# Hash-masked attention and two expert layers: head 0 placed by engines, hash two heads ahead, f32r code sums, 512-token steps, operands at multiples of 512 bytes

### Which function is being tuned?

```python
q_bits = (np.einsum('bhsd,dk->bhsk', q, proj) > 0).astype(np.int64)
k_bits = (np.einsum('bhsd,dk->bhsk', k, proj) > 0).astype(np.int64)
q_bucket, k_bucket = (np.sum(b * powers, axis=-1) for b in (q_bits, k_bits))
mask = q_bucket[:, :, :, None] == k_bucket[:, :, None, :]
scores = np.where(mask, scale * np.matmul(q, k.transpose(0, 1, 3, 2)), -1000000000.0)
attn = softmax(scores)
x = np.matmul(attn, v)                      # then (B*S, H*D)
h = x @ w_in                                # first layer, 512 -> 2048 -> 512
g = h * np.tanh(np.log1p(np.exp(np.minimum(h, 20.0))))
x = g @ w_out
h = x @ w_in2                               # second layer, 512 -> 1024 -> 512
solu = h * softmax(h)
out = layer_norm(solu) * g_ln @ w_out2
```

### What was edited?

Before head 0's scores GpSimd copies its high parts into place, and ScalarE and VectorE write its marks straight into q_lm and k_hm, the second code sum going to another PSUM bank; only its low parts still go by DMA. The order of the first loads is another. Bit sums and the first code sum of a head are made in tiles 4 and 5 two heads ahead, the second code sum in tile 0 one head ahead, and SyncE and GpSimd order their work accordingly. The operands of the code sums are f32r in place of bfloat16. The first layer takes 3 steps of 512 tokens for each slice (48 steps of 24 matmuls); the middle one covers the end of one batch and the start of the other, in two pieces of 256, and one tile serves for both the exponential and what is made of it. Padding moves the tiles that TensorE reads to multiples of 512 bytes. Fewer idle matmuls precede the first scores. At the end of attention GpSimd waits for two steps of the first layer before it adds the last head.

```diff
 KROW = 32
+FIRST_PAD = 96
...
 NF2 = DFF2 // P
-CH = HALF
+CH = 512
...
 
+        sb(top, "to_512_first", [P, FIRST_PAD], F32)
         x_hi = sb(top, "x_hi", [P, BATCH, KT, SEQ], F32R)
         x_lo = sb(top, "x_lo", [P, BATCH, KT, SEQ], F32R)
...
         st = sb(top, "st", [P, 32], F32)
 
+        sb(top, "to_512", [P, P - NF2 - 8 - 32], F32)
+
...
             marks = sb(att, "marks", [P, SEQ], F32R)
-            bits = sb(att, "bits", [P, HALF], BF16)
+            bits = sb(att, "bits", [P, HALF], F32R)
             p_hi = sb(att, "p_hi", [P, 2, P + DH], F32R)
             p_lo = sb(att, "p_lo", [P, 2, P + DH], F32R)
-            proj_raw = sb(att, "proj_raw", [P, 2, NBITS], F32)
             codes_raw = sb(att, "codes_raw", [P, P], F32)
-            codes_sb = sb(att, "codes_sb", [P, P], BF16)
-            bias_sb = sb(att, "bias_sb", [P, 2], F32)
+            codes_sb = sb(att, "codes_sb", [P, P], F32R)
             q_hh = sb(att, "q_hh", [P, 2, SEQ], F32R)
...
             junk = sb(att, "junk", [P, 2, 2, HALF], BF16)
+            proj_raw = sb(att, "proj_raw", [P, 2, NBITS], F32)
+            bias_sb = sb(att, "bias_sb", [P, 2], F32)
             nmax = sb(att, "nmax", [P, 2], F32)
...
         NL = NF - NEARLY
         with ExitStack() as one:
-            e_sb = sb(one, "e_sb", [P, 2, CH], F32)
             u_sb = sb(one, "u_sb", [P, 2, CH], F32)
+            e_sb = u_sb
...
+
+        sb(top, "rest", [P, DM], F32)
         w_late = sb(top, "w_late", [P, NL, 2, 2, DM], F32R)
 
         def loads(k):
@@ -245,18 +255,32 @@
         s_mh = sem("pool_minus_half")
         s_st_out = [sem("out_stored_0"), sem("out_stored_1")]
 
+        def tokens(tile, kt, first, count):
+
+            b, at = first // SEQ, first % SEQ
+            if at + count <= SEQ:
+                return tile[:, b, kt, at:at + count]
+            half = tile[:, b, kt, at:SEQ]
+            return bass.AP(half.tensor, half.offset, [half.ap[0], [KT * SEQ - at, 2], [1, SEQ - at]])
+
         def xs(tile, c, kt):
-            return tile[:, c // 2, kt, CH * (c % 2):CH * (c % 2) + CH]
+            return tokens(tile, kt, CH * c, CH)
+
+        def like(psum, c):
+
+            if CH * c // SEQ == (CH * c + CH - 1) // SEQ:
+                return psum[:, 0:CH]
+            return psum[:, 0:CH].rearrange("p (a n) -> p a n", a=2)
...
                         pe.wait_ge(s_wl, f - NEARLY + 1)
-                if f == 0 and c % (NCH // BATCH) == 0:
-                    pe.wait_ge(s_xl, NPAIR // BATCH * (c // (NCH // BATCH) + 1))
+                if f == 0:
+                    pe.wait_ge(s_xl, NPAIR // BATCH * ((CH * c + CH - 1) // SEQ + 1))
                 upto(s_hu, pe, m - 3)
-                o = ph[m % 4][:, 0:CH]
+                o = like(ph[m % 4], c)
                 for kt in range(KT):
                     w = [wpart(f, hi, 0)[:, P * kt:P * kt + P] for hi in (True, False)]
...
 
+            def code_bank(i, half):
+
+                if isinstance(i, int) and i == 0 and half == 1:
+                    return ptr[1][:, 0:3].rearrange("p a n -> p (a n)")
+                return pm[:, 0:HALF]
+
             @block.sync
             def _(sp):
                 def row_of(dram, i):
@@ -361,20 +391,25 @@
 
                     if not exists(i, NHEAD):
                         return
+                    upto(s_sc, sp, QT * (i - 1))
+                    if i > 0:
+                        place_hi(i, s)
+                    sp.wait_ge(s_lo, i + 1)
+                    sp.dma_start(q_lm[0:DH, s].bitcast(F32), qk_lo[0:DH].bitcast(F32)).then_inc(s_dl, 16)
+                    sp.dma_start(k_hl[DH:P, s].bitcast(F32), qk_lo[DH:P].bitcast(F32)).then_inc(s_dl, 16)
+
+                def place_hi(i, s):
...
 
                 def place_marks(i, s):
                     if not exists(i, NHEAD):
                         return
                     sp.wait_ge(s_mk, 2 * (i + 1))
+                    upto(s_sc, sp, QT * (i - 1))
                     sp.dma_start(q_lm[DH:P, s].bitcast(F32), marks[0:DH].bitcast(F32)).then_inc(s_md, 16)
...
 
                 load_qk(0, 0)
+                sp.dma_start(id_sb[:], ident).then_inc(c_ready, 16)
                 load_v(0, 0)
-                sp.dma_start(id_sb[:], ident).then_inc(c_ready, 16)
                 load_qk(1, 1)
+                place(0, 0)
                 load_v(1, 1)
-                place(0, 0)
                 load_qk(2, 0)
-                sp.dma_start(g_sb[:], g_ln).then_inc(c_ready, 16)
-                sp.dma_start(w_raw[:, 0, :], w1[0]).then_inc(wld[0], 16)
-                sp.dma_start(w_raw[:, 1, :], w1[NEARLY + 1]).then_inc(wld[1], 16)
-                place_marks(0, 0)
                 place(1, 1)
                 load_qk(3, 1)
                 load_v(2, 0)
+                sp.dma_start(w_raw[:, 0, :], w1[0]).then_inc(wld[0], 16)
+                sp.dma_start(g_sb[:], g_ln).then_inc(c_ready, 16)
+                sp.dma_start(w_raw[:, 1, :], w1[NEARLY + 1]).then_inc(wld[1], 16)
 
                 def body(t):
                     for h in range(2):
                         i = 2 * t + h
                         before = i - 1
                         pair = t if h else t - 1
+                        place_marks(i + 1, 1 - h)
                         spread_inverse(before, 1 - h)
+                        load_v(i + 3, 1 - h)
+                        move_pv(before, 1 - h)
                         spread_inverse_2(before, 1 - h, pair)
-                        move_pv(before, 1 - h)
-                        place_marks(i + 1, 1 - h)
-                        load_v(i + 3, 1 - h)
                         place(i + 2, h)
                         load_qk(i + 4, h)
...
                     pool.wait_ge(ldq[s], LOAD * (head + 1))
                     pool.wait_ge(s_bits, i)
-                    pool.wait_ge(s_dh, PLACED_HI * i)
+                    upto(s_dh, pool, PLACED_HI * (i - 1))
                     pool.wait_ge(s_dl, PLACED_LO * i)
...
 
+                pool.wait_ge(s_hi, 1)
+                for n, (to, part) in enumerate(((q_hh[0:DH, 0], qk_hi[0:DH]), (k_hl[0:DH, 0], qk_hi[DH:P]),
+                                                (q_hh[DH:P, 0], qk_hi[0:DH]), (k_hm[0:DH, 0], qk_hi[DH:P]))):
+                    upto(s_first, pool, n)
+                    nc.gpsimd.tensor_copy(to, part).then_inc(s_first, 1)
+                pool.wait_ge(s_first, 4)
                 split_v(0, 0, 0)
                 split_qk(1, 1, 0)
 
                 def body(t):
                     for h in range(2):
                         i = 2 * t + h
+                        split_qk(i + 2, h, t + 1)
                         split_v(i + 1, 1 - h, t + h)
-                        split_qk(i + 2, h, t + 1)
...
                 act.wait_ge(c_zero, 4)
-                nc.scalar.activation(codes_sb[:], codes_raw[:], ACT.Copy)
                 nc.scalar.activation(p_hi[0:DH, :, 0:NBITS], proj_raw[0:DH], ACT.Copy)
                 nc.scalar.activation(p_hi[DH:P, :, KROW:KROW + NBITS], proj_raw[DH:P],
                                      ACT.Copy).then_inc(c_phi, 1)
+                nc.scalar.activation(codes_sb[:], codes_raw[:], ACT.Copy).then_inc(c_code, 1)
+                for half in range(2):
+                    act.wait_ge(s_code, half + 1)
+                    nc.scalar.activation(q_lm[DH:P, 0, HALF * half:HALF * half + HALF],
+                                         code_bank(0, half)[0:DH], ACT.Relu,
+                                         bias=bias_sb[0:DH, 0:1]).then_inc(s_qm, 1)
                 exp(0, 0, 0)
...
                     if half == 0:
-                        upto(s_md, dve, MARKED * i)
+                        upto(s_md, dve, MARKED * (i - 1))
...
                 bit(0)
                 for half in range(2):
-                    mark(0, half)
+                    dve.wait_ge(s_code, half + 1)
+                    nc.vector.tensor_scalar(k_hm[DH:P, 0, HALF * half:HALF * half + HALF],
+                                            code_bank(0, half)[DH:P], bias_sb[DH:P, 0:1],
+                                            bias_sb[DH:P, 1:2], ALU.add, ALU.max).then_inc(s_mk, 1)
                 row_max(0, 0)
                 row_max(1, 1)
...
-                            if j == 2:
+                            first = isinstance(i, int) and i == 0
+                            if j == 0 and not first or j == 2 and first:
                                 mark(i + 1, 1)
                             gg, c = (jj // 2) % 2, jj % 2
                             for b in range(2):
@@ -659,11 +710,14 @@
                                                         ALU.subtract).then_inc(s_pl[b], 1)
                                 if j == 5 and b == 0:
                                     row_sums(i, h)
-                            if j == 0:
+                            if j == 0 and first:
                                 bit(i + 1)
-                            if j == 1:
+                            if j == 1 and first:
```

(77 more changed lines are left out.)

### What did one profiled run look like?

How to read it: one execution, slowest core, us unless ns; L and a number is a source line. 1 busy time by engine, 2 the same in 40 slices (tenths; PEclk the granted TensorE clock), 3 DMA queues, 4 the chain that set the end, 5 groups by cost and what they waited for, 6 DMA issues and landing times.

```text
span 701.6 us, 11664 instructions
## 1 busy us (share of the span) xinstructions
PE 659.4 (94%) x3918; PEld 609.0 (87%) x3918; DVE 477.4 (68%) x984; ACT 367.4 (52%) x794; POOL 164.7 (23%) x138
## 2 busy tenths in 40 slices
PE   5789999999999889799999999999999999999997
PEld 3688888888888788799999999999999988888885
DVE  1678888888888877787565556556767666464643
ACT  1566777766776767476454445445666422121212
POOL 4136655656666652400000000000000000000000
PEclk9799999999999999999999999999999999999999
DMA  9567676666666551132000000000221000000001
GB/s 245 129 170 195 165 193 168 176 176 157 176 157 185 146 135 25 46 126 92 1 0 1 2 1 1 0 2 18 64 70 61 1 1 30 16 31 15 31 15 46
DMA packets 26809, 57.36 MB, mean 82 GB/s; under 512 B 6544, under 2 KB 8848, under 8 KB 26768
## 3 DMA queue, kind: packets, MB, share of 16 engines
q1 hardware_dynamic: 26336, 56.76, 29.8%
q10 hardware_dynamic: 432, 0.07, 0.1%
HBM read 25.31 MB, written 3.19 MB: 41 GB/s over the span
## 4 chain that ended last, share of the span: by engine, by line
PE 86%; issue 3%; ACT 3%; DMA 3%; DVE 3%; SPq 1%; POOL 0%; ACTq 0%; POOLq 0%
PE pv_out L739 10%; PE probs_t L722 9%; PE h L323 9%; PE out L1059 8%; PE acc L923 6%; PE acc L924 6%; PE acc L925 6%; PE h L306 6%; PE h L305 6%; PE h L304 6%; PE scores L713 5%; PE scores L714 5%; ACT probs L544 2%; PE y_t L1045 1%; PE hash L698 1%
## 5 line engine op out<-in xcount | busy, mean ns | idle before, releaser
L626 DVE TENSOR_SCALAR_CACHE_REDUCE junk<-scores 128x768 bf16<-128x768 f32 x96 | 91.9, 958 | 48.1 <-PE scores L714 45.6
L656 DVE TENSOR_TENSOR pt_lo<-probs_t,pt_hi 128x384 fp32r<-128x384 f32 x192 | 98.8, 550 | 2.0 <-ACT pt_hi L582 1.9
L953 POOL TENSOR_TENSOR st<-st 128x1 f32<-128x1 f32 x12 | 6.6, 550 | 389.1 <-DVE st L1007 389.1
L544 ACT ACTIVATE probs<-scores,nmax 128x768 f32<-128x768 f32 x96 | 87.1, 907 | 17.7 <-DVE junk L626 17.7
L713 PE MATMUL scores<-k_hl,q_hh 128*128 128x384 f32 x192 | 67.6, 352 | 30.0 <-ACT probs L544 18.8
L831 ACT ACTIVATE e_sb<-h 128x384 f32<-128x384 f32 x64 | 31.4, 490 | 113.7 <-PE h L306 113.7
L739 PE MATMUL pv_out<-pt_hi,v_hl 128*128 128x256 f32 x288 | 79.9, 307 | 0.6 <-ACT pv_sb L555 0.6
L722 PE MATMUL probs_t<-id_sb,probs 128*128 128x128 f32 x576 | 79.6, 273 | 0.7 <-DVE pt_lo L656 0.7
L582 ACT ACTIVATE pt_hi<-probs_t 128x384 fp32r<-128x384 f32 x96 | 47.1, 491 | 56.9 <-PE probs_t L722 56.8
L880 DVE TENSOR_SCALAR e_sb<-e_sb 128x384 f32<-128x384 f32 x64 | 25.0, 391 | 72.3 <-ACT e_sb L831 72.3
L722 PEld LDWEIGHTS probs_t<-id_sb,probs 128*128 128x128 f32 x576 | 68.2, 140 | 5.8 <-issue 1.5
(11 more groups left out here) (114 smaller groups left out, 1688.0 us busy)
## 6 DMA issues: line engine op xcount, KB each, us to landing
w_raw<-in_w SPq DMA_DIRECT2D x16, 512.0 KB, 3.8
qk_raw<-in_qk_t SPq DMA_DIRECT2D x16, 384.0 KB, 4.7
q_hh<-qk_hi SPq DMA_DIRECT2D x32, 192.0 KB, 3.6
w_raw<-in_w SPq DMA_DIRECT2D x16, 256.0 KB, 2.5
v_raw<-in_v SPq DMA_DIRECT2D x16, 192.0 KB, 3.4
k_hl<-qk_hi SPq DMA_DIRECT2D x16, 192.0 KB, 4.2
k_hm<-qk_hi SPq DMA_DIRECT2D x16, 192.0 KB, 4.5
q_lm<-qk_lo SPq DMA_DIRECT2D x16, 192.0 KB, 4.5
```

The lines of the kernel that those rows point to most:

```text
L544: nc.scalar.activation(probs[:, j % 2].rearrange("p (a n) -> p a n", a=2), ps[j % 2][:, :, 0:HALF], ACT.Exp, bias=nmax[:, j % 2:j % 2 + 1] ...
L626: nc.vector.tensor_scalar(junk[:, j % 2], ps[j % 2][:, :, 0:HALF], -SCALE, None, ALU.mult, ALU.min, accum_out=nmax[:, j % 2:j % 2 + 1]).th ...
L656: nc.vector.tensor_tensor(pt_lo[:, gg, 3 * b:3 * b + 3, c, :], ptr[b][:, 0:3, :], pt_hi[:, gg, 3 * b:3 * b + 3, c, :], ALU.subtract).then_ ...
```

### What were the times without the change?

| | |
|---|---|
| time, median of 3 runs | 702.86 us (701.97 to 703.13) |
| the profiled execution: its own time, and its span | 703.38 us, 701.6 us |
| busy share of the span | TensorE 94%, VectorE 68%, ScalarE 52%, GpSimd 23% |
| chain that ended last, by engine | TensorE 86%, ScalarE 3%, DMA 3%, VectorE 3%, issue 3% |
| 0 to 25 us: TensorE busy, granted clock (share of full), DMA share | 15.03 us, 0.80, 0.94 |
| 165 to 205 us: TensorE, VectorE, ScalarE busy | 36.83, 32.66, 28.65 us |
| 345 to 465 us: TensorE busy, matmuls | 120.00 us, 690 |
| a matmul of bfloat16 code sums | 0.27 us in the chain |
| one change of heads: issue of the two transfers of marks, start of the next head's first scores | 161.56 and 162.07 us, 165.29 us |
| attention ends, first layer, second layer (by the matmuls) | about 295 us, to about 600 us, to 701.6 us |

### Faster or slower?

Change in run time: -3.9%.

The changed kernel takes 675.2 us (median of 4 runs, 674.44 to 679.99) against 702.58 us: a ratio of 0.9605, 95% interval 0.9573 to 0.9638, or 27.4 us less. The prediction said 661 us with a range of 641 to 674, so the direction was right and the size was not. The profiled execution took 674.63 us, with a span of 672.8 us.

What follows compares the result with a forecast made beforehand. TensorE, busy 94% of the span, was taken to bound every stage. Gains of 9 us at the start, 21 in attention, 5 in mixture of experts and 7 from alignment made 42: 703 - 42 = 661 us, range 641 to 674.

Steps and rivals of the forecast that it cites:

- head 0 starts early: Start of the kernel: first scores near 12 us, removing about 8 us, and about 1 us more from TensorE's clock: 9.
- the stop of each head: Attention: 13 stops before new heads' scores, 18.8 us, read as the marks' transfer; hashing two heads ahead gains about 18.
- code sums in f32r: Attention: f32r instead of bfloat16 gives back about 0.28 us twice a head, 8 us in all.
- VectorE takes back: Attention: VectorE, at about 33 of each 40 us, becomes nearly full and takes back some 5 us.
- first layer, longer steps: Mixture of experts: 1536 matmuls of 384 columns, 267 us, become 1152 of 512, 262 us; gain 5 us.
- alignment: Some 1700 matmuls behind attention: if misplaced operands cause about 14 ns each, up to 24 us; counted as 7.
- The way to end slower: Two-piece middle reads and the shared exponential tile open a 0.9 us wait in 48 steps, giving 705 us; slower: chance 0.02.

### Why was the prediction right in direction and wrong in size?

The main cause of the measured 27.4 us is that the hash runs two heads ahead. Before, TensorE stopped for about 1.5 us before each new head's first scores (18.8 us in 13 stops, and 3.2 us in two more put down to the marks' transfer itself). With the hash alone put back to one head ahead in the changed kernel, these stops return and 23 us of the gain are lost: it took 700.1 us, 0.9932 of the time of the kernel before beside it, where the changed one took 0.9605.

The profile names ScalarE's exponentials as the releaser. One change of heads before the change (start us, us, what) and the second transfer of its marks (KB, median us from issue to landing):
```profile
163.12 0.72 PE pv_out L739 x6
164.23 0.99 ACT probs L544 x2
165.29 0.44 PE scores L713
```
```profile
k_hm<-marks SPq DMA_DIRECT2D x1, 192.0 KB, 3.0
```
It was issued at 162.07 us, so it landed at about 165.1, and the scores started at 165.29. The exponential that ends just before them is not one that they need: the program has them wait for the one before it, which started at 161.12 us. In the changed kernel the same one starts at 164.46 us, after the new head's first scores at 164.14:
```profile
164.46 0.90 ACT L586 ACTIVATE probs<-scores,nmax 128x768 f32<-128x768 f32 x1
```
The Trainium skill, "DMA: Bandwidth & Descriptors", section "Anatomy of one DMA — SWDGE (gpsimd) path", puts a transfer at about 2.0 us fixed plus its bytes over 436 GB/s; for 192 KB that is an estimate of 2.5 us, on a path of another engine than the one used here, and the trace's 3.0 decides.

The steps one by one, in us:

| step | forecast | in the profiles |
|---|---|---|
| head 0 starts early | 9 | -0.5 at head 1's first scores |
| the stop of each head | 18 | about 23 |
| code sums in f32r | 8 | -3 to 0 |
| VectorE takes back | -5 | not seen |
| first layer, longer steps | 5 | 8.6 with alignment |
| alignment | 7 | 4.6 with steps of 512, in the 8.6; none elsewhere |
| second layer | 0 | 0.4 |

- **Head 0's start: the step that failed most.** It was forecast that the first scores start near 12 us instead of 20.3 and that 9 us are gained. They did start at 11.28 us, and the scores of two tiles were done at 13 us. But TensorE then waits on one semaphore for two loads, the identity for the transposes and the 4 KB gain vector of the second layer. The change moved the latter behind the placing of head 1 in SyncE's order, so it was issued at 16.96 us and landed at 22.5. That wait of 8.8 us, and a granted clock at its lower level of 1.2 GHz until about 29 us (scores 0.32 us apart in the chain, 0.18 later), gave all back. With this one load issued early the kernel took 668.2 us, 8 us less. The forecast followed the data of the first scores and did not follow the next wait in TensorE's program.
- **The stops: right in mechanism, short in size.** It was forecast that the stops named for ScalarE are waits for the marks' transfer and that 18 us go. From head 1's first scores on, attention took 20.3 us less, though its 28 code sums had each become 0.10 us dearer; so some 23 in all, as the run with the hash put back says too. Waits explain about 20: the forecast took 13 stops of the 15, and one of the 15, head 1's, stayed. The rest is the restart. The first matmul behind a stop takes 0.44 us in the chain and others 0.18, 14 times, which makes 3.6 us.
- **Code sums: wrong in sign.** It was forecast that the 0.27 us of a bfloat16 sum and the 0.2 us it adds to the matmuls behind came from the change of types and would go with f32r, for 8 us. They come from the 64 rows. The sum became 0.37 us, and the stretch behind it stayed at 0.91. With the same sums over 128 rows, still in f32r, they were 0.17 and 0.71, and 9.2 us of idle weight loads fell to 0.3. With the sums back in bfloat16 the time was the same (ratio 0.9571 against 0.9605, the intervals overlapping).
- **VectorE: not what comes next.** 5 us were deducted because VectorE would be nearly full. In the changed kernel TensorE was busy for 199.3 of the 200 us from 45 to 245, so nothing was taken back. With the code sums over 128 rows something was: the kernel took 674.5 us, no measurable gain for 9 us of stalls removed. But there TensorE has 107 of these 200 us in the chain instead of 194. Most of the rest is transfers (33) and GpSimd (31), and less is VectorE (14), which was busy for 181 us against 184. At one of the longest pieces of that chain the marks' transfer, landing at 122.5 us, had stood in SyncE's order behind a wait for GpSimd's split of the first layer's weights, done at 116.39. No run moves that split, so what it costs is not shown. A right reading of the code sums would not have brought the 8 us either.
- **First layer.** 12 us were forecast for longer steps and alignment, and 8.6 came. Without the padding a matmul of 512 columns took 230.2 ns and with it 226.2, so alignment is worth 4.6 us here, not 7: of the time above the 213 ns that 512 columns need at 2.4 GHz, 13 ns remain with everything aligned. With steps of 384 tokens and the padding kept the kernel was 7 us slower, 5.0 of it in 1536 matmuls at 172.9 ns instead of 1152 at 226.2, and 2.3 in waits for VectorE at the layer's start and at changes of step, which the forecast had left out. These 4.6 and 7 us were each read with the other change in place and do not add up. From before to after, the matmuls went from 1536 at 173.9 ns (267.1 us) to 1152 at 226.2 (260.6), 6.5 us, and the waits from 4.3 to 2.5.
- **The way to end slower.** It was put at 0.9 us in each of 48 steps, for 705 us; that product gives 704. No such wait came: TensorE was busy for 119.89 of 120 us in the middle of the layer, and its waits in the whole layer were 2.5 us.

### What carries over to other kernels?

When the first work of an engine is made to start earlier, read its program on to the next wait and ask for every load behind that semaphore: a 4 KB load in the wrong place of a queue's order cost 8 us here. A wait that falls at the same point of each round, a few us after a transfer was issued, may be that transfer's, whatever engine the view names: add its landing time to its issue, and look when the named work was needed. Before a stall is priced as a gain, look what is next, and not only for the engine with the highest busy share: 9 us of stalls on TensorE were worth nothing measurable, since the chain then went through GpSimd, busy for 135 of 200 us, and the transfers queued behind it. Where two changes act on the same stretch, what each is worth with the other in place is not a share of the total.

### What did the runs show of the hardware that was not expected?

- Among matmuls over 128 rows, the weight load of one over 64 rows is not overlapped with the matmul before it, and neither is the next load of 128 rows behind it: 0.17 us idle on each side, 26 times each, in f32r, and the same stretch of 0.91 us behind a bfloat16 sum. Over 128 rows both idle times go. The Trainium skill, "TensorE: Matmul & The Clock Gate", section "The mechanism", says in one place that weight loads overlap running matmuls only where their row groups differ, and in another that one bound for the background weight buffer is pulled ahead too. The trace does not agree with the first as it stands: full loads of 0.19 us over the same 128 rows hide behind matmuls 173 ns apart, and those that were not hidden are the ones beside a matmul of another number of rows. The measurement decides.
- TensorE's operands off multiples of 512 bytes cost about 4 ns for each f32r matmul of 512 columns in the first layer (230.2 against 226.2) and 1 ns for one of 384 (173.9 before the change, 172.9 with padding and the same step). In the second layer the same move of the tiles changed nothing (1.81 against 1.82 us for eight). Which of the tiles matters, and whether a smaller multiple would do, no run here shows.
- The granted clock can fall in the middle of the kernel for a difference in waits that looks small. With 128 rows TensorE was busy for 2.63 of the 5 us from 280 to 285 us, and the clock granted in the next 5 us was 0.67 of full:
```profile
280.00:285.00 5.00, 2.63 (x12) 1.86 (x11) 5.00 (x6) 3.42 (x5) 2.71 (x3) 0.99 0.03 13
285.00:290.00 5.00, 5.00 (x16) 3.90 (x16) 4.64 (x8) 1.87 (x3) 0.00 (x0) 0.67 0.34 105
```
In the changed kernel it was busy for 3.69 and 3.95 us in these two stretches, the same 7.6 us together, and the clock stayed at 1.00. It is not tied to the 128 rows: with the sums in bfloat16, without the padding and with steps of 384 tokens, 0.66, 0.75 and 0.68 of full were granted in one of the same two stretches. Such a fall costs at most 1.7 us here, so differences of that size between two of these runs need the clock looked at first.
